# An MLP gate computed as h / (1 + exp(-1.702 h)) with the division on VectorE

### Which function is being tuned?

```
h = x @ w_in
g = h * (1.0 / (1.0 + np.exp(-1.702 * h)))
return (g @ w_out).astype(np.float32)
```

### Which lines change?

ScalarE writes exp(-1.702 h) in place of the sigmoid. VectorE adds 1 to it, takes the reciprocal, and multiplies by `h`, each waiting for the one before. The activation table with exponential and logarithm is loaded once, after the attention, and the loads around the routing's functions go.

```diff
--- before.py
+++ after.py
@@ -290,7 +290,9 @@
         xs_high = sem("xs_high")
         xs_low = sem("xs_low")
         hidden = sem("hidden")
-        sigmoided = sem("sigmoided")
+        gate_exped = sem("gate_exped")
+        gate_plus = sem("gate_plus")
+        gate_inverted = sem("gate_inverted")
         gated = sem("gated")
         g_high = sem("g_high")
         g_low = sem("g_low")
@@ -792,6 +794,7 @@
                         par = m // 3
                         act.wait_ge(raw_loaded[par], i * 16 + 16)
                         nc.scalar.activation(split_dst(i, par)[0], raw_src(par), ACT.Copy).then_inc(raw_high, 1)
+            nc.scalar.preload_act_table_set("natural_log_exp_and_others")
             act.wait_ge(consts_ready, 4)
             turned(0, 0, 0)
             turned(0, 0, 2)
@@ -889,19 +892,15 @@
                         copy_y(g - 1, 2)
                     act.wait_ge(hidden, n + 1)
                     after(act, g_low, n - 1)
-                    nc.scalar.activation(gate[c % 2][:], h_ps[c % 2][:, 0:TG], ACT.Sigmoid, scale=1.702).then_inc(sigmoided, 1)
+                    nc.scalar.activation(gate[c % 2][:], h_ps[c % 2][:, 0:TG], ACT.Exp, scale=-1.702).then_inc(gate_exped, 1)
                     if c < FC - 1:
                         high_of_gate(n, c)
                     if 3 <= c < 3 + GT and not first:
                         copy_x2T(g - 1, c - 3)
                     if c == 7 and not first:
-                        nc.scalar.preload_act_table_set("natural_log_exp_and_others")
                         soften(g - 1)
-                        nc.scalar.preload_act_table(ACT.Sigmoid)
                     if c == 8 and not first:
-                        nc.scalar.preload_act_table_set("natural_log_exp_and_others")
                         second(g - 1)
-                        nc.scalar.preload_act_table(ACT.Sigmoid)
                     if g == NG - 1:
                         if c >= 2 and c % 2 == 0:
                             high_of_job(c - 2)
@@ -1216,7 +1214,11 @@
                     if c == 1 and not first:
                         copy_y(g - 1)
 
-                    dve.wait_ge(sigmoided, n + 1)
+                    dve.wait_ge(gate_exped, n + 1)
+                    nc.vector.tensor_scalar_add(gate[c % 2][:], gate[c % 2][:], 1.0).then_inc(gate_plus, 1)
+                    dve.wait_ge(gate_plus, n + 1)
+                    nc.vector.reciprocal(gate[c % 2][:], gate[c % 2][:]).then_inc(gate_inverted, 1)
+                    dve.wait_ge(gate_inverted, n + 1)
                     nc.vector.tensor_tensor(gate[c % 2][:], h_ps[c % 2][:, 0:TG], gate[c % 2][:], ALU.mult).then_inc(gated, 1)
                     if not first:
                         if c == 6:
```

### What does the profiler show before the change?

One profiled execution on the slowest core, in us unless ns is written; L12 is line 12 of the kernel. 1 busy time (PEld: TensorE's weight loads), 2 busy tenths in 40 slices (PEclk: granted clock), 3 DMA queues, 4 the chain that ended last, 5 costly groups with the idle time before them and its releaser, 6 DMA issues.

```text
span 1077.9 us, 17244 instructions
## 1 busy us (share of the span) xinstructions
PE 1001.4 (93%) x5952; PEld 903.7 (84%) x5952; DVE 476.7 (44%) x1199; ACT 418.1 (39%) x983; POOL 203.6 (19%) x209
## 2 busy tenths in 40 slices
PE   5777677999999999999999999999999999999993
PEld 4666666989999899999999878999999999999992
DVE  3677664232332433323445464545454545454311
ACT  4677774223433334234344431433333333333110
POOL 3455453000100200202002021203030303030301
PEclk9899887999999999999999998999999999999997
DMA  6677857910000100101023153736353535453201
GB/s 153 152 177 163 181 137 238 377 38 1 34 29 1 61 1 1 61 1 51 21 80 112 59 161 113 207 114 188 108 171 109 176 109 177 119 157 99 77 13 49
DMA packets 171822, 115.19 MB, mean 107 GB/s; under 512 B 90111, under 2 KB 147455, under 8 KB 171744
## 3 DMA queue, kind: packets, MB, share of 16 engines
q1 hardware_dynamic: 162864, 86.78, 29.5%
q0 software_dynamic: 8880, 27.43, 7.3%
HBM read 80.39 MB, written 35.75 MB: 108 GB/s over the span
## 4 chain that ended last, share of the span: by engine, by line
PE 83%; DMA 4%; issue 3%; DVE 3%; ACT 2%; SPq 2%; POOL 2%; ACTq 0%; POOLq 0%; DVEq 0%
PE bank L1575 20%; PE bank L1604 20%; PE bank L1483 19%; PE bank L1498 19%; DMA w_raw<-moe_w_out 2%; DMA w_raw<-moe_w_in 1%; PE bank L1519 1%; POOL W L659 1%; PE bank L1420 1%; PE bank L1405 1%; PE bank L1428 1%; ACT qT L767 1%; PE bank L1512 1%; PE bank L1442 1%; ACT prob L779 1%
## 5 line engine op out<-in xcount | busy, mean ns | idle before, releaser
L1604 PE MATMUL bank<-We,hs 128*128 128x512 f32 x960 | 234.4, 395 | 1.8 <-DVE hs L1157 1.8
L1575 PE MATMUL bank<-xe,We 128*128 128x320 f32 (+1 forms) x1440 | 229.8, 315 | 0.0
L1575 PEld LDWEIGHTS bank<-xe,We 128*128 128x128 f32 x1440 | 220.1, 188 | 8.3 <-issue 0.2
L1483 PE MATMUL bank<-xs,W 128*128 128x384 f32 x1152 | 221.8, 342 | 1.7 <-DVE xs L1041 1.7
L1498 PE MATMUL bank<-W,gs 128*128 128x512 f32 x864 | 214.1, 393 | 0.0
L1483 PEld LDWEIGHTS bank<-xs,W 128*128 128x128 f32 x1152 | 205.1, 190 | 6.9 <-issue 1.9
L1604 PEld LDWEIGHTS bank<-We,hs 128*128 128x128 f32 x960 | 179.0, 190 | 36.1 <-issue 1.9
L1498 PEld LDWEIGHTS bank<-W,gs 128*128 128x128 f32 x864 | 160.8, 188 | 29.6
L874 ACT ACTIVATE hs<-bank 128x320 fp32r<-128x320 f32 (+2 forms) x128 | 55.1, 436 | 273.2 <-PE bank L1575 267.2
L1157 DVE SCALAR_TENSOR_TENSOR hs<-bank,hs 128x320 fp32r<-128x320 f32 (+2 forms) x128 | 62.1, 490 | 222.3 <-ACT hs L874 222.2
L1220 DVE TENSOR_TENSOR gate<-bank,gate 128x384 f32<-128x384 f32 x96 | 53.4, 556 | 140.1 <-ACT gate L892 139.9
(11 more groups left out here) (164 smaller groups left out, 809.9 us busy)
## 6 DMA issues: line engine op xcount, KB each, us to landing
raw<-moe_w SPq DMA_DIRECT2D x128, 256.0 KB, 3.0
x_by_expert<-x SPq DMA_DIRECT2D x8, 1320.0 KB, 16.1
xg<-x_by_expert SPq DMA_DIRECT2D x160, 64.0 KB, 2.4
q_raw<-q SPq DMA_DIRECT2D x32, 144.0 KB, 2.8
k_raw<-k SPq DMA_DIRECT2D x32, 144.0 KB, 4.3
out<-x SPq DMA_DIRECT2D x6, 768.0 KB, 7.3
v_even<-v SPq DMA_DIRECT2D x32, 128.0 KB, 2.6
v_odd<-v SPq DMA_DIRECT2D x32, 128.0 KB, 2.7
```

Of the source, the lines that this page charges most:

```text
L1483: ins = nc.tensor.matmul(h_ps[c % 2][:, 0:TG], w_in_s[:, wl, c, d], xs[:, xl, d], start=(d == 0 and wl + xl == 0), stop=(d == DC - 1 and x ...
L1575: ins = nc.tensor.matmul(h_bank(k, c, h)[:, 0:w], entry(max(k, 0), c, 0, wl)[:, d * P:(d + 1) * P], x[:, xl, d, h * w:(h + 1) * w], start= ...
L1604: ins = nc.tensor.matmul(ye_ps[SMALL if k == 0 else t][:], h_buf(k, c, hl)[:, t * P:(t + 1) * P], entry(max(k, 0), c, 1, wl), start=(c == ...
```

### How long did it take before?

| | |
|---|---|
| time, median of 3 runs | 1073.03 us (1072.48 to 1073.62) |
| the profiled execution's own time | 1079.6 us |
| its span | 1077.9 us |
| TensorE (PE) busy | 1001.4 us, 93% |
| VectorE (DVE) busy | 476.7 us, 44% |
| ScalarE (ACT) busy | 418.1 us, 39% |
| TensorE busy from 340 to 400 us | 60.00 us of 60 |
| mean granted clock of TensorE | 0.966 |
| sigmoid, L892 | 96 times, mean 491 ns |
| first and last product of the gate, L1220 | 178.2 us and 595.3 us |

### What happened to the run time?

The kernel now needs 7.7% more time.

| | before | changed |
|---|---|---|
| time, median of 4 runs each | 1072.76 us | 1156.87 us (1153.24 to 1163.58) |
| span of the profiled execution | 1077.9 us | 1161.8 us |
| first and last product of the gate | 178.2 and 595.3 us | 182.3 and 673.0 us |

The ratio is 1.0765, with a 95% interval of 1.0715 to 1.0814.

A forecast was written before the change was run, and what follows sets the result against it. TensorE was taken to bind at 4.19 us a chunk, then VectorE at 5.1 to 5.6: 490 to 540 us over 96 chunks plus some 60, against about 425, loses 125 to 175 us. Predicted 1215 us, range 1165 to 1255.

The forecast's parts named there:

- VectorE becomes the limit, with its instructions in series: In the MLP, VectorE's addition, reciprocal, product, copy wait, subtraction and handovers take 5.1 to 5.6 us a chunk, against 4.19 us.
- the reciprocal costs time for each element: On VectorE, the 17 ns over an addition on three elements are extra time per element, 5.8 ns each.
- The rival: The 17 ns are fixed start-up: reciprocal about 0.57 us, VectorE about 2.9 of 4.19 us, time 1072 us; same 17%.
- the size of the series: VectorE's work and waits per MLP chunk add up to 5.1 to 5.6 us, 490 to 540 us over 96 chunks.
- the term for the reciprocal of 384 elements: VectorE's reciprocal per chunk: 0.16 + 384 x 6.8 ns = 2.8 us, up to some 3.4 us.
- The upper 3.4 us: Upper length of VectorE's reciprocal per chunk, if the three-element case hides part of the cost.
- The addition in front of it: VectorE's 128x384 addition ahead of the reciprocal takes at most 0.56 us a chunk.
- The lowest loss that the forecast added up, 125 us: Lower end of the kernel's forecast loss of 125 to 175 us, against an MLP of about 425 us now.
- a remark on a shorter addition and on overlaps: A somewhat shorter addition and overlaps pull the loss toward the lower end of 125 to 175 us; no separate size given.
- The 60 us for routing, splits and copies: Routing, input splits, copies and first expert weights, in line on VectorE too, add some 60 us, estimated from their rows.
- the removed table loads return nothing: The MLP's table loads go, but ScalarE is not the limit, so their removal gains nothing.

The follow-up runs named there:

- the reordered kernel: Changed kernel with VectorE's next addition and reciprocal ahead of this chunk's low part, ScalarE's next exponential ahead of this chunk's high part; 1146.8 us, ratio 1.0648.

### Why was the prediction wrong?

The forecast was 1215 us, in a range from 1165 to 1255; the kernel took 1156.87 us, up from 1072.76.

The main cause of the loss is that VectorE's reciprocal of 128x384 takes 2.55 us, which with addition, product, low part and the wait for ScalarE's high part makes 4.60 us in series for each of 96 chunks, where TensorE needs 4.19 us. The numbers that show it: with the sigmoid kept and two additions of 0.0 in place of addition and reciprocal the kernel took 1082.1 us, 7 us over the kernel before and 75 us under the changed one; with a reciprocal of half the columns (1.35 us) in a series of 3.4 us the period stayed at 4.19 us and the kernel took 1095.3 us; with two such halves the period was 4.78 us and the time 1195.8 us, of which by its periods some 20 us belong to table loads that it kept. The longer period of the chunks explains only about half of the loss: 0.41 us in 95 periods is 39 of the 73.6 us that the stretch from first to last product grew. Of the other 35 us, 17.5 us lie in the last token group, in which VectorE also splits the first expert's weights, and 12 us in the four groups with routing, where this work stands in line on VectorE with the longer series. Even with the reordered kernel's period of 4.20 us in quiet chunks (those in which nothing but the MLP runs) the time was 1146.8 us.

- That VectorE becomes the limit, with its instructions in series: right. The quiet chunks show them back to back with one wait of 0.59 us, and TensorE, full before, is busy 56.83 of 60 us from 340 to 400 us. Letting the next chunk's reciprocal run during that wait took the quiet period from 4.60 to 4.20 us with the same instructions.
- That the reciprocal costs time for each element: right. It takes 176 ns for 3 elements, 1353 ns for 192 and 2553 ns for 384, a straight line of (2553 - 176) / 381 = 6.24 ns an element on a fixed 157 ns. The rival, that the 17 ns by which a reciprocal of three elements is longer than an addition of three are a fixed start-up, fell.
- The step that failed is the size of the series, and in it first the term for the reciprocal of 384 elements: 2.8 to 3.4 us were forecast, 2.55 us measured. The 17 ns were a difference to an addition, 5.8 ns an element, and I put them on top of the 1.04 ns of a product. An addition of SBUF to SBUF takes (353 - 159) / 381 = 0.51 ns an element, and 0.51 + 17 / 3 = 6.2 ns is close to the 6.24 ns measured. The upper 3.4 us rested on a guess that three elements hide part of the cost; the line through three sizes has no such part. The Trainium skill, VectorE: DVE Perf Modes, section "What auto-detection actually checks", says that an operation with a single source may run in a mode of two elements a cycle when source and destination are in SBUF, and that `tensor_tensor` reaches only the mode for 16-bit tensors; the 0.51 ns of the addition beside the 1.04 ns of the product agree.
- The addition in front of it was bounded at 0.56 us and took 0.35 us. At the lower end of the forecast the two terms are off by about as much, 0.25 and 0.21 us a chunk; at the upper end the reciprocal is off by 0.85 us. The series is 4.60 us and not 5.1 to 5.6: 96 times at least 0.5 us is some 49 us or more too much. The lowest loss that the forecast added up, 125 us, becomes 76 us by that, and the stretch from first to last product grew by 73.6 us. That sum gave 1197 us at the least, so the lower bound of 1165 us had only a remark on a shorter addition and on overlaps behind it.
- The 60 us for routing, splits and copies, now in line on VectorE: about right. From first to last product it is 490.7 us, and the 95 periods between them, at 4.60 us, are 437.0, which leaves 53.7 us (the kernel before, at 4.19 us, leaves 19.0). The share of the last token group, where VectorE also splits the first expert's weights, is large: it went from 66.7 to 90.4 us.
- That the removed table loads return nothing: true of the kernel before, in which TensorE was busy 60.00 of 60 us across four of them, but wrong in a kernel whose pace VectorE sets. With the loads put back into the changed kernel it took 1174.7 us, a ratio to before of 1.0937 in place of 1.0765, and the two periods of a group in which they stand grew from 11.0 to 15.2 us. The forecast asked only what binds before the change. The forecast had no loads in the changed kernel, and there are none, so this error didn't move its sum; but the change gives some 18 us back that way, which it would otherwise have cost on top. The Trainium skill, ScalarE: Activation LUTs, section "What ACT_TABLE_LOAD costs", gives 1283 ns for a load and some 1380 ns of drain beside it for a switch to another set. The traces have the 1.28 us of the load, but no drain: in the kernel before, where the set does change, a load runs from 348.48 to 349.76 us and the next function starts at 349.77 us. The measurement decides.

### What carries over to other kernels?

Add up, for each stage, the series of the engine that the change loads, with its waits for the others, and hold it against the period of the engine that binds: below it the added work is free (1.35 us cost nothing in the quiet chunks), above it every 0.1 us counts once for each chunk, and other work that cost nothing before (routing, splits, table loads) comes onto the path. Take the price of an element from the difference of two sizes of the same operation, and where there is only a tiny one, add the difference to the rate of the operation that it was compared with (here that gives 6.2 ns for 6.24, in one case). Where the series has a wait in it, look at the order first, but look at the borders too: the better order, with the next chunk's addition and reciprocal ahead of this one's low part, won 0.4 us a quiet chunk and 17.6 us within the six groups of tokens, and gave 10.2 us back at their five borders.

### What did the runs show of the hardware that was not expected?

- VectorE's reciprocal has a long but even price, 6.24 ns an element by 176, 1353 and 2553 ns for 3, 192 and 384 columns, against 0.51 ns for an addition (159 ns for 3 columns, 353 for 384) and 1.04 ns for a product (556 ns for 384, with the addition's 159 ns as that of 3). The Trainium skill, VectorE: DVE Perf Modes, section "First, the fixed hardware budget", describes it as an iterated division with a repeat count of 8. Read as eight cycles an element at that page's 0.96 GHz, it would be 8.3 ns, an estimate; the measured 6.24 ns is less, and the measurement decides.
- TensorE's granted clock was lower in some of the stretches in which TensorE idled, and not in all. The kernel before had a granted clock of 1.00 from 220 to 600 us. In the changed kernel, where TensorE is busy 54 to 57 of 60 us, it was 1.00 from 220 to 340 us and from 460 to 580 us, 0.97 from 340 to 460 us, 0.94 from 580 to 640 us (50.08 of 60 us busy), and 0.83 at the end of the MLP. The rows below have the stretch, its length, then the busy time of TensorE, its weight loads, VectorE, ScalarE and GpSimd with their instructions, the granted clock, and the DMA's share and GB/s. The first expert's twelve matmuls behind a gap of 3.62 us took 4.58 us, and 2.99 us in the kernel before. So 0.83 there is time at the lower of the two levels, 1.2 and 2.4 GHz, behind an engine that stood still. What these dips add to the total wasn't tried.

```profile
660.00:670.00 10.00, 7.30 (x34) 5.74 (x33) 8.71 (x10) 2.84 (x6) 0.00 (x0) 1.00 0.37 113
670.00:680.00 10.00, 6.38 (x21) 4.78 (x21) 5.12 (x7) 1.75 (x3) 0.00 (x0) 0.83 0.16 53
680.00:690.00 10.00, 10.00 (x60) 8.62 (x59) 3.21 (x8) 4.40 (x8) 0.45 (x2) 1.00 0.16 54
```
